# Fewer rows zeroed early in a routed expert layer: two experts' slots by one block write, empty rows of the other six by indirect transfers later

### What does this kernel compute?

```python
# 1. linear attention with decay, blocks of 64 positions: B=2, H=8, S=768, head_dim 64
intra = einsum('bhic,bhjc->bhij', qb, kb) * Dmask;  intra = einsum('bhij,bhjd->bhid', intra, vb)
inter = einsum('bhid,bhde->bhie', qb * lam_pow, kv_state)
kv_state = lam_block * kv_state + einsum('bhsd,bhse->bhde', kb * rev_pow, vb)

# 2. mixture of experts, E=8, D=512, F=1024: each token goes to one expert
fresh_e = argmax(x @ w_gate)
e = fresh_e if s == 0 or sigmoid(x @ w_local) < 0.5 else prev_e
p = exp(l - max(l)) / (sum(exp(l - max(l))) + 1e-9)
out[s] = p[e] * (relu(x[s] @ w1[e]) @ w2[e])

# 3. gate from a causal convolution of 5 taps, value and output projections 512 x 512
y = (sigmoid(conv(x)) * (x @ w_val)) @ w_out
```

### What does the change do?

One block write of 1 MB clears the slots of experts 0 and 1, where four writes cleared 4 MB. For experts 2 to 7, VectorE works out from the counts which rows stay empty, and GpSimd sends 12 indirect writes of zeros (two of 128 rows for each expert) after its last scatter and a weight split; rows that are not empty get an index out of bounds and are skipped. The load of the rows of experts 2 and later waits for these writes. Expert 1's rows are loaded before its second weight unit instead of after it.

```diff
+CLEARED = 2
-            def clear_slots(n):
-                rows = SLOTS * P * UNIT // (SLOTS * DM)
-                sp.dma_start(x_slots[n * rows:(n + 1) * rows, :].rearrange("(p a) n -> p (a n)", p=P),
-                             zeros[:, :]).then_inc(slots_zero, 16)
+            def clear_slots():
+                rows = CLEARED * CAP
+                sp.dma_start(x_slots[0:rows, :].rearrange("(p a) n -> p (a n)", p=P),
+                             zeros[:, 0:rows // P * DM]).then_inc(slots_zero, 16)
...
-            clear_slots(0)
-            clear_slots(1)
+            clear_slots()
             for t in range(RING, TILES):
...
                 load_tile(t)
-                if t == RING:
-                    clear_slots(2)
-                    clear_slots(3)
...
-            sp.wait_ge(lo_ok[1], 2)
-            load_unit(1, 1)
             for s in range(2):
                 sp.wait_ge(scattered[s], 16 * (TILES // 2))
             sp.wait_ge(first.xt, 2)
             sp.dma_start(x_in[:, :, :], slot_rows[1]).then_inc(first.x_in, 16)
-            for i in range(2, RING):
+            for i in range(1, RING):
                 sp.wait_ge(lo_ok[i], 2)
                 load_unit(1, i)
...
                         sp.wait_ge(first.xt, 2 * e + 4)
+                        sp.wait_ge(emptied, 16 * 2 * (E - CLEARED))
                         sp.dma_start(x_in[:, :, :], slot_rows[bass.ds(e + 2, 1)].squeeze(0)).then_inc(first.x_in, 16)
...
+            nc.gpsimd.iota(row_slot[:, :, :], pattern=[[CAP, E - CLEARED], [P, 2]], base=CLEARED * CAP, channel_multiplier=1,
+                           allow_small_or_imprecise_dtypes=True).then_inc(rows_ok, 1)
+            nc.gpsimd.iota(row_at[:, :, :], pattern=[[0, E - CLEARED], [P, 2]], base=0, channel_multiplier=1,
+                           allow_small_or_imprecise_dtypes=True).then_inc(rows_ok, 1)
...
                 if t == 0:
-                    pool.wait_ge(slots_zero, 16 * (SLOTS * DM // (P * UNIT)))
+                    pool.wait_ge(slots_zero, 16)
...
             split_lo_half(2, 0)
+            pool.wait_ge(empty_ok, 1)
+            for e in range(E - CLEARED):
+                for a in range(2):
+                    nc.gpsimd.indirect_dma_start(
+                        x_slots, bass.IndirectOffsetOnAxis(ap=empty_u[:, e, a:a + 1], axis=0), zeros[:, 0:DM], None,
+                        bounds_check=SLOTS - 1, oob_is_err=False).then_inc(emptied, 16)
...
             link(nc.vector.tensor_copy(counts[:, :], ps_count))
+            dve.wait_ge(rows_ok, 2)
+            link(nc.vector.tensor_tensor(row_used[:, :, :], counts[:, CLEARED:E].unsqueeze(2).broadcast_to([P, E - CLEARED, 2]),
+                                         row_at[:, :, :], ALU.is_gt))
+            nc.vector.scalar_tensor_tensor(empty_u[:, :, :], row_used[:, :, :], FAR, row_slot[:, :, :], ALU.mult,
+                                           ALU.add).then_inc(empty_ok, 1)
```

More of the change, by code:

```diff
@@ L120, in moe_kernel @@
         over_n = sb("over_n", [P, E])
+        row_slot = sb("row_slot", [P, E - CLEARED, 2])
+        row_at = sb("row_at", [P, E - CLEARED, 2])
+        row_used = sb("row_used", [P, E - CLEARED, 2])
+        empty_u = sb("empty_u", [P, E - CLEARED, 2], U32)
         over_end = sb("over_end", [P, E])
@@ L210, in moe_kernel @@
         slots_zero = sem("slots_zero")
+        rows_ok = sem("rows_ok")
+        empty_ok = sem("empty_ok")
+        emptied = sem("emptied")
         dve_step = sem("dve_step")
```

### What did one profiled run look like?

One profiled execution on the slowest core, in us unless ns is written; L12 is line 12 of the kernel. 1 busy time (PEld: TensorE's weight loads), 2 busy tenths in 40 slices (PEclk: granted clock), 3 DMA queues, 4 the chain that ended last, 5 costly groups with the idle time before them and its releaser, 6 DMA issues.

```text
span 348.4 us, 6771 instructions
## 1 busy us (share of the span) xinstructions
PE 333.4 (96%) x2554; PEld 302.3 (87%) x2554; DVE 234.9 (67%) x514; ACT 177.6 (51%) x301; POOL 66.7 (19%) x65
## 2 busy tenths in 40 slices
PE   7997988989699999999999999999999999999996
PEld 6886877879589989899899898998999898889986
DVE  7887886789864944736818448368184799999910
ACT  2343654525523835636538346356283888577422
POOL 4633899635000000000000000000120550000000
PEclk9999999999899999999999999999999999999999
DMA  7999999406786384693783955937321450100112
GB/s 215 417 414 383 406 400 391 160 12 236 253 289 242 121 307 176 193 348 119 263 284 120 293 189 176 349 111 278 114 87 47 125 167 30 60 32 31 61 62 91
DMA packets 30764, 70.15 MB, mean 201 GB/s; under 512 B 2320, under 2 KB 2832, under 8 KB 30224
## 3 DMA queue, kind: packets, MB, share of 16 engines
q1 hardware_dynamic: 26192, 59.25, 47.8%
q0 software_dynamic: 1920, 6.29, 5.5%
q10 hardware_dynamic: 2624, 4.22, 3.2%
HBM read 55.08 MB, written 14.68 MB: 200 GB/s over the span
## 4 chain that ended last, share of the span: by engine, by line
PE 69%; DMA 16%; DVE 6%; ACT 3%; issue 2%; SPq 2%; POOL 1%; ACTq 0%; POOLq 0%; DVEq 0%
PE bank L1312 66%; DMA qkv_sb<-qkv 11%; DMA x_slots<-x_all,slot_u 3%; DMA x_in<-x_slots 2%; DVE w_raw L1243 2%; PE bank L1469 2%; SPq L369 1%; DVE w_sp L1207 1%; ACT w_raw L780 1%; DVE scores_sb L920 1%; POOL x_slots L518 1%; ACT w_raw L782 1%; DVE w_raw L1258 0%; PE bank L1515 0%; POOL q_scaled L498 0%
## 5 line engine op out<-in xcount | busy, mean ns | idle before, releaser
L1312 PE MATMUL bank<-w_sp,h_sp 128*128 128x512 f32 (+1 forms) x480 | 108.5, 385 | 0.1
L1312 PEld LDWEIGHTS bank<-w_sp,h_sp 128*128 128x128 f32 x480 | 87.5, 191 | 17.3 <-DVE w_raw L1258 0.3
L1312 PE MATMUL bank<-x_sp,w_sp 128*128 128x256 f32 x768 | 93.6, 283 | 0.0
L1312 PEld LDWEIGHTS bank<-x_sp,w_sp 128*128 128x128 f32 x768 | 93.1, 192 | 0.5
L1048 DVE TENSOR_TENSOR w_sp<-w_raw,w_sp 128x1024 fp32r<-128x1024 f32 x64 | 77.9, 1258 | 13.9 <-ACT w_sp L638 13.6
L638 ACT ACTIVATE w_sp<-w_raw 128x1024 fp32r<-128x1024 f32 x68 | 68.5, 1056 | 16.2 <-PE bank L1312 15.3
L1122 DVE SCALAR_TENSOR_TENSOR h_sp<-bank,h_sp 128x512 fp32r<-128x512 f32 x32 | 22.1, 690 | 55.2 <-ACT h_sp L679 55.2
L679 ACT ACTIVATE h_sp<-bank 128x512 fp32r<-128x512 f32 x32 | 19.1, 597 | 45.3 <-PE bank L1312 45.2
L1312 PE MATMUL bank<-w_sp 128*128 128x384 f32 x192 | 35.4, 338 | 0.5 <-ACT w_sp L766 0.5
L580 POOL DMA_INDIRECT x_all<-y_slots,early_u x3 | 3.8, 1278 | 167.5 <-DMA y_slots<-y_out 166.9
L1312 PEld LDWEIGHTS bank<-w_sp 128*128 128x128 f32 x192 | 33.4, 188 | 2.0 <-DVE w_sp L1207 0.8
(11 more groups left out here) (148 smaller groups left out, 371.8 us busy)
## 6 DMA issues: line engine op xcount, KB each, us to landing
w_raw<-w SPq DMA_DIRECT2D x32, 1024.0 KB, 5.7
qkv_sb<-qkv SPq DMA_DIRECT2D x22, 512.0 KB, 14.0
x_slots<-zeros SPq DMA_DIRECT2D x4, 1024.0 KB, 15.3
x_in<-x_slots SPq DMA_DIRECT2D x7, 512.0 KB, 6.8
y_slots<-y_out ACTq DMA_DIRECT2D x7, 512.0 KB, 5.4
out<-x_in SPq DMA_DIRECT2D x11, 256.0 KB, 2.0
w_raw<-w_val SPq DMA_DIRECT2D x1, 1024.0 KB, 5.1
w_raw<-w_out SPq DMA_DIRECT2D x1, 1024.0 KB, 5.9
```

Of the source, the lines that this page charges most:

```text
L1312: return nc.tensor.matmul(o, lhsT, rhs, start=start, stop=stop, skip_group_check=free)
```

### How long did it take before?

| | |
|---|---|
| median of 3 runs | 349.95 us (349.63 to 351.56) |
| the profiled execution's own time | 350.25 us |
| its span in the profile | 348.4 us |
| busy share: TensorE (PE), VectorE (DVE), ScalarE (ACT), GpSimd (POOL) | 96%, 67%, 51%, 19% |
| HBM read, written | 55.08 MB, 14.68 MB |
| chain that ended last: PE, DMA, DVE, ACT | 69%, 16%, 6%, 3% |

### What was predicted before the run?

It took transfers through full DMA engines to bound the attention stage, with the engines the limit afterwards. 349.95 - 5.5 (attention stage) - 2.2 (expert 1's rows) gave about 342.3 us, range 339.3 to 346.0.

### Faster or slower?

The kernel now needs 2.4% less time.

| | before | after |
|---|---|---|
| median, first measurement | 350.09 us | 342.07 us (341.86 to 342.30) |
| ratio, with its 95% interval | | 0.9764 (0.9734 to 0.9794) |
| median, measured again | 348.24 us (347.10 to 349.97) | 341.99 us (341.05 to 342.18), ratio 0.9808 (0.9761 to 0.9855) |
| span of the profiled execution | 348.4 us | 340.0 us |
| attention stage, 20 to 60 us: TensorE busy | 35.5 of 40 us | 40.0 of 40 us |

The account below looks back on a forecast made before the run.

Parts of the forecast that it names:

- The first stage: Attention stage, transfer-bound from 20 to 60 us: removing 3 MB of zeros, 7.5 us of transfer, gains 5.5 us.
- the discount: Attention stage: not all 7.5 us comes back, since GpSimd and TensorE become the limit; 5.5 us counted.
- Expert 1's rows: Last scatter's landing, 4.7 us longer by contention with the second weight unit; TensorE gains at most 2.9 us, 2.2 counted.
- two small VectorE operations: Ahead of the probabilities that expert 1's transposes also wait for; gain counted as 2.2 us, at most 2.9.
- The indirect writes: 12 GpSimd writes, 12 to 15 us from about 84 us, landed before expert 2's rows near 118 us; no TensorE cost.

### Why was the prediction right, and where its terms were off?

The forecast was 342.3 us with a range of 339.3 to 346.0; measured were 342.07 us against 350.09.

**The main cause.** In the kernel before, 3 MB more of zeros went through full DMA engines (share 1.02 to 1.04 from 20 to 60 us) among the loads of the attention tiles, and TensorE and GpSimd stood waiting for those tiles. With these 3 MB put back into the changed kernel, into a tensor that nobody waits for, the time rose from 342.07 to 346.08 us: 4.0 us, or 4.8 us by the ratios to the kernel before in each measurement (0.9764 and 0.9902), which is half of the gain or somewhat more. The other gain is the load order: with that alone, the kernel before went from 349.59 to 345.36 us, 4.2 us. The indirect writes that replace the clears take some 0.7 us back: that much separates the changed kernel with the 3 MB put back (346.08 us) from the kernel with only the new order (345.36 us).

**The first stage: mechanism right, size nearly.** The prediction took 7.5 us of transfers out, said that the engines would become the limit, and counted 5.5 us. The lead at the last scatter is 4.4 to 4.9 us in the traces, and 4.0 to 4.8 us were measured by putting the bytes back. The reason for the discount was right: TensorE was busy 20.00 of 20 us in both stretches after the change, and with 1 MB put back the last scatter was issued at 75.60 us, as without it, so about a third of the removed transfers had stopped counting.

**Expert 1's rows: mechanism right, one term missing.** The prediction read the last scatter's long landing, 7.41 us, as contention with the second weight unit. With only the order changed it landed in 3.7 us, and the idle 2.9 us of TensorE were gone. The prediction counted 2.2 us, afraid that two small VectorE operations would delay the probabilities; in the changed kernel TensorE starts the transposes without idle time, so nothing of that shows. What it left out is the clock: after the idle 2.90 us the granted clock fell to 0.50, that is 1.2 GHz, and the next 48 matmuls took 12.76 us. Without the idle time they took 11.19. The two together make 4.5 us in the trace and 4.2 us in the measured time, about twice what was counted. Beside the new clearing the order is worth less, about 2.0 us: with the clearing alone changed the kernel took 344.11 us, with both 342.07.

**The indirect writes: the step that failed.** The prediction put them at nothing on TensorE's path: issued in 12 to 15 us from about 84 us on, and landed before "the rows of expert 2 are read only near 118 us". They were issued from 79.25 to 98.63 us, 19.4 us long, since the slower ones took up to 2.00 us of GpSimd and 0.30 us lay between two. The end of the issue still fell where the prediction had it; but the last write, issued at 97.66 us, took 7.36 us to land, for which the prediction had no term. In the kernel before, SyncE issued the load of expert 2's rows at 104.02 us, long ahead of TensorE's use at 117.34; after the change the load had to wait until 105.21 us, and TensorE, which now came more than 9 us earlier, waited 0.94 us. The prediction set the writes against a date of the old timeline, while its own gain moved that date. With 6 writes instead of 12 the wait was gone but the time stayed at 342.28 us, since weights that landed late held TensorE up by about 0.8 us instead.

**Why the sum was right.** In the two profiles the first stage gave 4.87 us by the last scatter, where 5.5 were counted; expert 1's rows with the clock gave 4.66 us, where 2.2 were counted; and at expert 2's rows 1.09 us were lost, where nothing was counted. These errors, 0.6 us too high, 2.5 too low and 1.1 too high, leave 8.44 us against 7.7, and the spans differ by the same 8.4 us. The medians moved by 8.0 us in the first measurement and 6.25 us in the second. That the sum came so near is in part luck: two errors offset most of the third. That the effects don't simply add was measured: the two halves of the change bring 4.2 and 5.5 us alone, 9.7 in all, and together 8.0 us at most.

### What carries over to other kernels?

In a stage whose DMA share is 1.0, a byte can count though nobody waits for it: look for writes that can move to a later stage, and price them by bytes over bandwidth, up to the point where the busiest engine has no idle time left (here 7.5 us of transfers gave 4.0 to 4.9). When TensorE waits some microseconds, look whether the granted clock falls behind the wait, and price the two together (here 2.9 and 1.6 us). And when work is moved into a later gap, date both ends of the gap in the new timeline, after the gain, and count the landing of the last transfer, not the issue.

### What did the runs show of the hardware that was not expected?

The clock did not fall after every wait. Waits of 0.94 us and 1.34 us for expert 2's rows (the changed kernel in its two profiles) left the granted clock at 1.00 in the windows that follow; waits of 1.91 and 2.90 us for expert 1's rows were followed by stretches of 2 us at 0.54 and 0.50. Nor did a wait of 1.76 us in the attention stage of the kernel before lower it (TensorE idle until 30.93 us, 1.00 in the windows from 28 to 34 us). Where the clock fell, it cost the same: 1.62 us on the transposes and the 48 matmuls after the wait of 2.90 us, 1.63 us after that of 1.91 us. Two falls are too few for a rule.

One GpSimd issue of an indirect transfer is not a constant. The instructions on the tile `x_slots` in the profile of the changed kernel:

```profile
L525 POOL DMA_INDIRECT x_slots<-x_all,slot_u x12: 975/1007/1167, 26.8 to 75.7; - x12
L566 POOL DMA_INDIRECT x_slots<-zeros,empty_u x12: 972/1111/2001, 79.2 to 97.7; - x12
```

These are the least, the median and the longest in ns: the scatters stay near 1.0 us, the writes of zeros go up to 2.0 us. No run tells why. The skipped rows moved next to no bytes: GpSimd's queue went from 6.29 to 7.14 MB, 0.85 MB for 12 writes that name 3 MB of rows. They were not free of packets, though. The queue went from 1,920 to 2,880 packets with 12 writes and to 2,400 with the 6 that find empty rows, so each write makes 80; the other 6, whose rows are all skipped, carried 480 packets, all under 512 bytes, and some 0.01 MB, and each still took GpSimd's issue.

A small transfer can take about twice as long beside a large one of another queue: the last scatter landed in 3.7 us without, and in 6.25 or 7.41 us with, a weight unit of 1 MB from SyncE beside it. The traffic alone does not explain all of the 7.41 us: in the kernel before the DMA share was 0.04 from 86 to 88 us, and the scatter had landed only at 87.95. The Trainium skill, "DMA: Bandwidth & Descriptors", section "Queues, rings and completion order", says that each DMA engine goes round the queues that have work, a packet at a time. By that rule the scatter shares the engines with the weight unit and is not put behind it; the longer landings agree in direction, but they would be longer in either case, and no run here shows the packets' order.
